# A decay table built through DRAM: two transfers and two written rows in place of eight on-chip transfers

### Which function is being tuned?

```python
# attention: batch 2, 8 heads, 768 tokens, head_dim 64, lam[h] in 0.97..0.99
Dmask = where(i >= j, lam[h] ** (i - j), 0)        # the decay table of a block
intra = (q_block @ k_block.T * Dmask) @ v_block
inter = (q_block * lam ** (i + 1)) @ kv_state
out   = intra + inter
kv_state = lam ** block * kv_state + (k_block * lam ** (block - 1 - j)).T @ v_block
# experts: 8 experts, 512 -> 1024 -> 512, expert of each token by argmax and a local gate
h = relu(x @ w1[e]);  y = softmax(logits)[e] * (h @ w2[e])
# channel mix: xk, xr mix each token with the one before it
k = relu(xk @ w_k);  out = sigmoid(xr @ w_r) * (k * k @ w_v)
```

### What does the change do?

The two rows of powers (partition 0 and partition 64 of `pw`, 4 KB each) are first written to a new DRAM tensor, `powers_dram`. The table then comes out of DRAM by two transfers, one per `a`, each with 128 x 4 windows of 512 B. SP writes row 0, waits for its landing and issues the transfer of `a = 0`. ACT waits for the landing of row 0, writes row 1, waits for its landing and issues the transfer of `a = 1`. VectorE and GpSimd wait for 32 (two landed transfers) instead of 128.

```diff
--- before.py
+++ after.py
@@ -71,6 +71,7 @@
             return ctx.enter_context(nc.semaphore(name))
 
 
+        powers_dram = nc.dram_tensor("powers_dram", [2, HP * 2 * P], F32).ap()
         xs_dram = nc.dram_tensor("xs_dram", [N + PAD, XW], F32).ap()
         ys_dram = nc.dram_tensor("ys_dram", [N + PAD, D], F32).ap()
 
@@ -192,7 +193,7 @@
         psT = [psS0, psS1]
 
 
-        names = ("lam_in powers_done decay_in ident_done zeros_done pad_out wg_in"
+        names = ("lam_in powers_out powers_done decay_in ident_done zeros_done pad_out wg_in"
                  " mu_in omu_done qs_done scores_ps AT_done kdec_done update_ps"
                  " dstate_done state_done o_ps keep_done xT_done x_ps logits_ps logits_done"
                  " iotas_done dve_step code_ps run_ps max_ps ranks_ps exp_in exp_done pos_done weights_done"
@@ -242,11 +243,11 @@
         def early_chunk(k):
             return (k % 2) * KD + k // 2
 
-        def decay_rows(eng, a, pair):
-
-            at = a * DH * HP * 2 * P + pair * 2 * P
-            powers = bass.AP(pw.tensor, at, [[HP * 2 * P, 1], [1, P], [1, P]])
-            eng.dma_start(decay[:, a, pair, :], powers).then_inc(s["decay_in"], 16)
+        def decay_rows(eng, a):
+
+            powers = bass.AP(powers_dram.tensor, a * HP * 2 * P, [[1, P], [2 * P, HP], [1, P]])
+            eng.wait_ge(s["powers_out"], 16 * a + 16)
+            eng.dma_start(decay[:, a, :, :], powers).then_inc(s["decay_in"], 16)
 
         def nth_update(t):
 
@@ -280,8 +281,8 @@
             load_qk(0)
             load_kv(0)
             sp.wait_ge(s["powers_done"], 1)
-            for pair in range(HP):
-                decay_rows(sp, 0, pair)
+            sp.dma_start(powers_dram[0:1, :], flat(pw[0:1, :, :])).then_inc(s["powers_out"], 16)
+            decay_rows(sp, 0)
             for t in range(1, RING):
                 load_qk(t)
                 load_kv(t)
@@ -344,7 +345,7 @@
             pool.wait_ge(s["zeros_done"], 2)
             pool.affine_select(out=ident[:, :], in_=ident[:, :], compare_op=ALU.not_equal, fill=1.0, base=0,
                                pattern=[[-1, P]], channel_multiplier=1).then_inc(s["ident_done"], 1)
-            pool.wait_ge(s["decay_in"], 128)
+            pool.wait_ge(s["decay_in"], 32)
 
             def decayed_k(t):
                 u = nth_update(t)
@@ -448,8 +449,9 @@
             act.dma_start(flat(wg_sb[:, :, :]), w_gl).then_inc(s["wg_in"], 16)
             act.dma_start(flat(mu_sb[:, :, :]), mu).then_inc(s["mu_in"], 16)
             act.wait_ge(s["powers_done"], 1)
-            for pair in range(HP):
-                decay_rows(act, 1, pair)
+            act.wait_ge(s["powers_out"], 16)
+            act.dma_start(powers_dram[1:2, :], flat(pw[DH:DH + 1, :, :])).then_inc(s["powers_out"], 16)
+            decay_rows(act, 1)
 
             def first_high(k):
                 c = early_chunk(k)
@@ -678,7 +680,7 @@
                 dve.wait_ge(s["logits_ps"], t + 1)
                 dve.tensor_copy(logits[:, t, :], psL[:, 0:E + 1]).then_inc(s["logits_done"], 1)
 
-            dve.wait_ge(s["decay_in"], 128)
+            dve.wait_ge(s["decay_in"], 32)
             decayed_scores(0)
             for t in range(NT):
                 if t + 1 < NT:
```

### What did one profiled run look like?

How to read it: one execution, slowest core, us unless ns; L and a number is a source line. 1 busy time by engine, 2 the same in 40 slices (tenths; PEclk the granted TensorE clock), 3 DMA queues, 4 the chain that set the end, 5 groups by cost and what they waited for, 6 DMA issues and landing times.

```text
span 512.1 us, 8018 instructions
## 1 busy us (share of the span) xinstructions
PE 470.8 (92%) x2723; PEld 401.0 (78%) x2724; DVE 274.3 (54%) x455; ACT 192.1 (38%) x315; POOL 146.8 (29%) x108
## 2 busy tenths in 40 slices
PE   6499999976899999999999999389999999999997
PEld 5389888965687778777778777279889889989985
DVE  2368795835565565647474747367534515535501
ACT  0123432042262626253444444266633614524400
POOL 0316771445226161708080808260000000000000
PEclk9699999997999999999999999769999999999999
DMA  5999871244738383838486831170010010001001
GB/s 105 267 400 349 293 275 42 106 172 140 239 126 284 125 278 120 274 104 266 134 265 218 273 107 41 53 205 9 3 41 22 0 41 20 0 20 41 0 22 41
DMA packets 27960, 70.67 MB, mean 138 GB/s; under 512 B 3232, under 2 KB 4256, under 8 KB 27936
## 3 DMA queue, kind: packets, MB, share of 16 engines
q1 hardware_dynamic: 21264, 54.80, 32.1%
q0 software_dynamic: 3360, 11.07, 6.9%
q10 hardware_dynamic: 3312, 4.48, 2.6%
HBM read 58.78 MB, written 11.04 MB: 136 GB/s over the span
## 4 chain that ended last, share of the span: by engine, by line
PE 69%; DVE 8%; issue 7%; ACT 4%; DMA 4%; POOL 3%; ACTq 2%; SPq 1%; POOLq 1%; DVEq 1%
PE bank L1025 17%; PE bank L1027 17%; PE bank L1026 17%; DVE wl L793 4%; ACT wh L495 3%; PE bank L936 3%; PE bank L960 2%; PE bank L949 2%; PE bank L1048 2%; PE bank L970 2%; POOL xs_dram L402 2%; PE bank L978 2%; DMA qk_sb<-in_qk_dram 2%; PE bank L1034 2%; DVE y_sb L808 1%
## 5 line engine op out<-in xcount | busy, mean ns | idle before, releaser
L793 DVE TENSOR_TENSOR wl<-raw,wh 128x1024 fp32r<-128x1024 f32 x48 | 81.1, 1730 | 1.0
L1025 PE MATMUL bank<-wh,hh 128*128 128x512 f32 x128 | 53.3, 417 | 3.6 <-DVE hl L787 2.5
L787 DVE TENSOR_TENSOR hl<-bank,hh 128x512 fp32r<-128x512 f32 x32 | 22.1, 689 | 63.4 <-ACT hh L491 63.3
L486 ACT ACTIVATE h_sb<-bank 128x512 f32<-128x512 f32 x32 | 19.1, 596 | 90.6 <-PE bank L1027 62.6
L1025 PE MATMUL bank<-wh,xh 128*128 128x512 f32 x128 | 51.6, 403 | 1.5 <-DVE xl L825 1.5
L365 POOL TENSOR_TENSOR wl<-raw,wh 128x1024 fp32r<-128x1024 f32 x16 | 51.2, 3203 | 1.3
L1027 PE MATMUL bank<-wh,hl 128*128 128x512 f32 x128 | 50.7, 396 | 0.0
L1026 PE MATMUL bank<-wl,hh 128*128 128x512 f32 x128 | 50.5, 395 | 0.0
L1027 PE MATMUL bank<-wh,xl 128*128 128x512 f32 x128 | 50.4, 394 | 0.0
L1026 PE MATMUL bank<-wl,xh 128*128 128x512 f32 x128 | 50.0, 390 | 0.0
L495 ACT ACTIVATE wh<-raw 128x1024 fp32r<-128x1024 f32 x48 | 48.9, 1053 | 0.0
(11 more groups left out here) (165 smaller groups left out, 952.9 us busy)
## 6 DMA issues: line engine op xcount, KB each, us to landing
raw<-in_w_dram SPq DMA_DIRECT2D x64, 512.0 KB, 4.8
qk_sb<-in_qk_dram SPq DMA_DIRECT2D x12, 512.0 KB, 7.4
kv_sb<-in_kv_dram SPq DMA_DIRECT2D x12, 512.0 KB, 6.1
x_tok<-xs_dram POOLq DMA_DIRECT2D x16, 258.0 KB, 3.8
ys_dram<-y_sb ACTq DMA_DIRECT2D x16, 256.0 KB, 2.8
out_dram<-o_sb SPq DMA_DIRECT2D x12, 256.0 KB, 2.0
raw<-in_w_k_dram SPq DMA_DIRECT2D x4, 512.0 KB, 4.5
raw<-in_w_v_dram SPq DMA_DIRECT2D x4, 512.0 KB, 4.9
```

The source lines that it names most:

```text
L486: act.activation(h_sb[:, g * D:(g + 1) * D], bank[g][:, :], ACT.Relu).then_inc(s["h_done"], 1)
L787: dve.tensor_tensor(hl[:, 4 * g:4 * g + 4, :], by(psT[g][:, :], 4), hh[:, 4 * g:4 * g + 4, :].bitcast(F32), ALU.subtract).then_inc(s["hl_d ...
L793: dve.tensor_tensor(parts[1 - p][1][:, c, :], raw[:, c, :], parts[1 - p][0][:, c, :].bitcast(F32), ALU.subtract).then_inc(s["part_l"], 1)
L1025: pe.matmul(ps, lhsT=a_high, rhs=b_high, start=start, stop=False)
```

### What were the times without the change?

| | us |
|---|---|
| median of 3 runs | 515.29 (515.16 to 515.41) |
| the profiled execution's own time | 513.64 |
| its span, from its first instruction to its last | 512.1 |
| PE busy | 470.8 (92% of the span) |
| DVE, ACT, POOL busy | 274.3, 192.1, 146.8 |
| bytes moved | 70.67 MB, mean 138 GB/s |

### Did it help?

New time over old: 0.996, so close to no change.

| | before | changed |
|---|---|---|
| median, first measurement (5 runs each) | 515.32 (515.16 to 515.54) | 513.35 (512.75 to 514.16) |
| ratio with its 95% interval | | 0.996 (0.9946 to 0.9975) |
| ratio measured again, later (10 runs against 13) | | 0.9997 (0.9974 to 1.0021) |
| profiled execution's own time, span | 513.64, 512.1 | 513.35, 511.8 |

The first measurement says 2.0 us faster; the second says 0.6 us by the medians and 0.15 us by the ratio, not to be told from nothing. The true gain is small, and the profiled executions show why it is so much smaller than the change made room for.

The account below looks back on a forecast made before the run. PE, 92% busy, was taken as the bound, its start held by two strands of waits. Update 3.7 us earlier, less 0.25 for the clock, gave 3.4 us: 515.29 to 511.9, range 508.0 to 517.0.

Parts of the forecast that it names:

- What bounds: Start of kernel: PE waits on two strands, the table and SP's queue ahead of `qk`, ending 0.3 us apart.
- Source of the table's price: Table transfers: 51 GB/s because a queue's packets all read one partition; from DRAM, 1.3 us per 256 KB.
- third rival (dear packets): Table transfers: short packets stay dear at 51 GB/s whatever the source; 519 us, up to 525; chance 0.16.
- The written rows: Writes to DRAM ahead of the transfers: row 0 lands in 1.8 us, at 7.7; row 1 in 2.3, at 10.0.
- Transfer 0: SP's table transfer: issued at 7.7, packets from 8.9, 1.3 us for 256 KB, to 10.2.
- Transfer 1: ACT's table transfer: issued at 10.0 behind four loads (5.4 us), table whole at 17.3; bounds 12.5 to 18.7.
- A transfer is served about in the order of issue across both queues: ACT's table transfer: rule read from `mu_sb` landing behind `kv`; puts 5.4 us of loads ahead.
- second rival: ACT's table transfer takes turns with loads, packet by packet: table at 19.0, update at 20.1, 513.8 us; chance 0.22.
- From the table to PE: Table to update of chunk 0: `kdec` takes 1.06 us, update at 18.4 in place of 22.05, gain 3.7 us.
- The clock: PE's return at the update: 2.3 us at half clock, 1.15 lost against 0.9 before, so 0.25 worse.
- the 1.5 kept for it: Later clock falls after routing and gather: change taken as zero, with 1.5 us kept on either side.
- The prediction's own sign of being wrong: Table whole outside 15.5 to 19, or the update's shift not found at the end within 1.5 us.

Follow-up runs that it names:

- x9: Kernel before, with only the load of `qk` of chunk 1 moved ahead of SP's wait for the powers; 513.93 us, ratio 0.9984.
- x2: Changed kernel, but SP holds the loads of chunk 1 and on until the table is whole; 510.05 us, ratio 0.9932 to the kernel before.
- x3: Changed kernel, but eight transfers out of DRAM, one for each pair of heads; 512.64 us, ratio 0.9973 to the kernel before.
- x12: Changed kernel, but both rows written at once, one table transfer ahead of the loads, 50 discarded products after chunk 0's scores; 507.22 us, ratio 0.9857 to kernel before.
- x1: Changed kernel, but both rows written at once and both table transfers on SP's queue ahead of every load; 507.36 us, ratio 0.9877 to the kernel before.
- x10: Changed kernel, but ACT writes its row beside SP's and both engines wait for both rows; 508.28 us, ratio 0.9879 to the kernel before.
- x8: Changed kernel measured once more, unchanged; 514.33 us, ratio 0.9997 to the kernel before.
- x11: Kernel before, with 108 in place of 24 discarded identity products behind the scores of chunk 0; 513.30 us, ratio 0.9979.

### Why was the prediction right, and where it was not?

**What bounds, right.** Two strands of nearly equal length; SP's queue went from 11.58 to 7.53 (8.3 had been forecast) and PE's scores to 13.04 (12). "An edit that shortened only one would bring nothing" was too strong: in x9 the load alone moved the update 2.3 us ahead, half of it through the scores that no longer ran at half clock ahead of the update, half through a table 1.15 us earlier.

**Source of the table's price, right.** x9 keeps 47 to 52 GB/s with the on-chip source and no load beside it; x2 and x3 land quickly from DRAM. That it is the common partition, as the prediction has it, fits but was not told apart from the on-chip source as such. The third rival (dear packets) is out: 3.2 us a transfer in x2, issue and landing included, and a table of 512 KB in 4.6 us in x12. (Its threshold of 3.1 us a transfer is 85 GB/s, not 83.)

**The written rows, right, and cheaper.** 1.22 and 1.24 us against 1.8 and 2.3. Transfer 1 was issued at 8.42, not 10.0.

**Transfer 0, a little low.** It landed 4.0 us after its issue, where 1.2 + 1.3 + completion, about 2.9, had been summed.

**Transfer 1, wrong: this is the step that failed.** "A transfer is served about in the order of issue across both queues" gave a table at 17.3 from an issue at 10.0, four loads ahead. With the issue at 8.42 the same rule has at most two loads ahead and gives about 14 (9.6 + 2.7 + 1.3 + 0.4); measured was 18.96, also beyond the forecast's own upper bound of 18.7. The second rival had it: turns, packet for packet, 442 to 410. It named 19.0 for the table and 20.1 for the update (measured 18.96 and 20.07), partly by luck, since three of its terms were off: its issue was 1.6 us too late; its first packet, 1.2 us behind the issue in the sum, came 4.3 us behind it (12.7); and its packets then took 5.5 us, not 7.4, since one of the table cost 28 ns (0.144 x 16 x 5 us / 410) and not 62. The rule of the Trainium skill that the prediction names there (DMA: Bandwidth & Descriptors, "Queues, rings and completion order") has each engine go round between the queues that have work, packet by packet. From 12.7 us on the trace agrees with it in its counts. That rule alone does not explain the first 4 us without a packet. The small `mu_sb` had misled: it shows only such a late start.

**From the table to PE, right in kind.** 1.1 us to the update, as computed.

**The clock, too low.** 1.15 us lost had been taken, 2.2 were (4.4 us at half clock), beyond the bound of 1.9. With the 0.5 us given back behind the chunks, inside the 1.5 kept for it, the profiled gain is 0.3. The prediction's own sign of being wrong, a shift at the update (1.98) that is not found at the end within 1.5 us, is thus met in the profiled pair; what it had too small is the clock's share within the chunks.

**The number.** 511.9 was forecast, 513.35 and 514.33 measured, both in the range, and 513.8 was the second rival's. The forecast's gain of 3.4 us is 2.0 by the first measurement and 0.6 by the medians of the later one.

### What carries over to other kernels?

A small transfer that work waits for is better issued before the bulk loads, on whichever queue: 0.87 us later and behind a load, it cost 6.75 us here. When a transfer is made cheap, look at what it frees and what the freed queue will put in its way; here the loads that came 4 us earlier took back nearly all that the table had won. Many windows of one partition were quicker read from a DRAM copy: with both rows written at once (1.7 us) and the table issued ahead of the loads, it was whole 6.4 to 6.6 us after the powers were ready (x1, x10, x12), in place of 13.9.

### What did the runs show of the hardware?

A transfer on one queue can wait over 4 us for its first packet while the other queue's loads flow (issued at 8.42, first packet at 12.7), and then shares about packet for packet, not byte for byte: 512 B packets beside 4 KB packets got an eighth of the bytes (0.21 MB beside 1.81 MB). Two queues whose on-chip sources were one partition each moved about 50 GB/s together, with the engines shown 70% busy. After a rest of PE, half clock lasted 3.75 (before), 4.4 (changed) and 5.8 us (x8) from the moment of its return at about 20 us, in kernels that differ little. The work behind the chunks took 427.2 to 430.7 us in the profiled executions, so a gain of 1 to 2.3 us at the end of the chunks can be lost, or seem to grow (1.66 us in x11's profile became 2.8 of span), at the end of the kernel. What sets that was not settled.
